# Linear attention ahead of two expert layers: two sets of PSUM banks and a new order of TensorE's work

### Which function is being tuned?

```python
# q, k, v: (2, 8, 768, 64); lam: one decay per head
for b in range(nb):                                  # blocks of 64 positions
    intra = einsum('bhic,bhjc->bhij', qb, kb) * Dmask         # lam ** (i - j), lower triangle
    intra = einsum('bhij,bhjd->bhid', intra, vb)
    inter = einsum('bhid,bhde->bhie', qb * lam_pow, kv_state)
    out[:, :, sl] = intra + inter
    kv_state = lam_block * kv_state + einsum('bhsd,bhse->bhde', kb * rev_pow, vb)
x = out as (1536 tokens, 512)
x = (silu(x @ w_gate) * (x @ w_val)) @ w_out         # width 1536
out = gate_w * (relu(x @ w1[e]) @ w2[e])             # e = argmax of the router's logits
```

### What was edited?

Each tile uses the set of banks of its parity, and there are four `pt` tiles in place of two. TensorE's order becomes: state product, key-value product, scores of the next tile, value product of this tile. The value product goes through the heads in order, so that the two halves of the bank alternate. The first two tiles, whose state is zero, have no state product and no fading, and their new state is a plain copy; the last two have no key-value product and no state update. The decay table is made in 4 operations of 128x512 instead of 8 of 128x128. TensorE does 8 products on the identity matrix at the start. VectorE takes `xl` of a tile after the weighing of the next one, and the splits of the first two weight chunks move behind the loop over the tiles. The hardware loops over the tiles are written out.

```diff
@@ -124,10 +126,11 @@
         rowpow = sb("rowpow", [P, H], F32, region1)
         rowinv = sb("rowinv", [P, H], F32, region1)
         key_decay = sb("key_decay", [P, H, 1], F32, region1)
+        scaled = sb("scaled", [P, 2, NPAIR, CH], F32, region1)
         decay = sb("decay", [P, 2, NPAIR, CH], F32, region1)
         qs = [sb(f"qs{i}", [P, NPAIR, CH], F32, region1) for i in range(2)]
         kd = [sb(f"kd{i}", [P, H, D], F32, region1) for i in range(2)]
-        pt = [sb(f"pt{i}", [P, NPAIR, CH], F32, region1) for i in range(2)]
+        pt = [[sb(f"pt{i}_{z}", [P, NPAIR, CH], F32, region1) for z in range(2)] for i in range(2)]
         state = [sb(f"state{b}", [P, NPAIR, P], F32, region1) for b in range(B)]
         faded = [sb(f"faded{b}", [P, NPAIR, P], F32, region1) for b in range(B)]
         region1.close()
...
@@ -243,10 +249,14 @@
         def att_part(s, part):
             return stage[s][:, part * DM:(part + 1) * DM]
 
+        def token_cols(n):
+            first = n % 2 * S + n // 2 * CH
+            return slice(first, first + CH)
+
         def expert_bufs(par):
             return ((ewh0, ewl0), (ewh1, ewl1))[par]
 
-        S_EVEN, O_BANK, K_BANK = 0, 2, 3
+        S_BANK, O_BANK, K_BANK = (0, 4), (2, 6), (3, 7)
         GATE_BANK, VAL_BANK, ROUTE_BANK, ROWS_BANK = 4, 5, 6, 7
         RANK_COL = GTT * 2 * E
         Y_BANK, H_BANK, T_BANK = 0, 4, 6
...
@@ -353,26 +362,39 @@
             pool.wait_ge(pair_step, 8)
             pool.wait_ge(pool_setup, 7)
 
-            with pool.Fori(0, NT // 4) as i:
-                for s in range(4):
-                    n = i * 4 + s
-                    pool.wait_ge(landed[s], i * 16 + 16)
-                    pool.wait_ge(pt_ready, n * 2)
-
-                    nc.gpsimd.tensor_tensor(qs[s % 2][:, :, :], att_part(s, 1).rearrange("p (a i) -> p a i", a=NPAIR),
-                                            powers[:, H:H + NPAIR, 1:1 + CH], ALU.mult)
-                    pool.wait_ge(key_ready, 1)
-                    pool.wait_ge(kv_landed[s], i * 16 + 16)
-                    nc.gpsimd.tensor_tensor(
-                        kd[s % 2][:, :, :].rearrange("p (a z) d -> p z a d", z=2),
-                        att_part(s, 2).rearrange("p (a z d) -> p z a d", a=NPAIR, z=2),
-                        key_decay[:, :, :].rearrange("p (a z) o -> p z a o", z=2).broadcast_to([P, 2, NPAIR, D]),
-                        ALU.mult).then_inc(qk_ready, 1)
-                    pool.wait_ge(state_ready, n * 2)
-                    nc.gpsimd.tensor_tensor(faded[s % 2][:, :, :], state[s % 2][:, :, :],
-                                            powers[:, H:H + NPAIR, P:P + 1].broadcast_to([P, NPAIR, P]),
-                                            ALU.mult).then_inc(faded_ready, 1)
-
+            def keys(n):
+                s = n % 4
+                pool.wait_ge(kv_landed[s], n // 4 * 16 + 16)
+                pool.wait_ge(key_ready, 1)
+                if n >= 2:
+                    pool.wait_ge(kv_ready, n - 1)
+                nc.gpsimd.tensor_tensor(
+                    kd[n % 2][:, :, :].rearrange("p (a z) d -> p z a d", z=2),
+                    att_part(s, 2).rearrange("p (a z d) -> p z a d", a=NPAIR, z=2),
+                    key_decay[:, :, :].rearrange("p (a z) o -> p z a o", z=2).broadcast_to([P, 2, NPAIR, D]),
+                    ALU.mult).then_inc(kd_ready, 1)
+
+            def queries(n):
+                s = n % 4
+                pool.wait_ge(landed[s], n // 4 * 16 + 16)
+                if n >= 4:
+                    pool.wait_ge(inter_done, n - 3)
+                nc.gpsimd.tensor_tensor(qs[n % 2][:, :, :], att_part(s, 1).rearrange("p (a i) -> p a i", a=NPAIR),
+                                        powers[:, H:H + NPAIR, 1:1 + CH], ALU.mult).then_inc(qs_ready, 1)
+
+            def fade(n):
+                pool.wait_ge(state_ready, 2 * (n - 1))
+                nc.gpsimd.tensor_tensor(faded[n % 2][:, :, :], state[n % 2][:, :, :],
+                                        powers[:, H:H + NPAIR, P:P + 1].broadcast_to([P, NPAIR, P]),
+                                        ALU.mult).then_inc(faded_ready, 1)
+
+            for n in range(NT):
+                if n < LAST_STATE:
+                    keys(n)
+                if n >= 2:
+                    queries(n)
+                if 2 <= n < LAST_STATE:
+                    fade(n)
 
             pool.wait_ge(o_ready, NT)
             nc.gpsimd.memset(ones[:, :], 1.0)
...
@@ -487,49 +509,67 @@
         def _(pe):
             mm = nc.tensor.matmul
 
-            def attention_tile(i, s):
-                n = i * 4 + s
-                b = s % 2
+            def scores(n):
+                s = n % 4
                 kt = att_part(s, 0).rearrange("p (a j) -> p a j", a=NPAIR)
                 qt = att_part(s, 1).rearrange("p (a j) -> p a j", a=NPAIR)
-                v = att_part(s, 3)
-                pe.wait_ge(landed[s], i * 16 + 16)
-                pe.wait_ge(pt_ready, n * 2)
-
+                pe.wait_ge(landed[s], n // 4 * 16 + 16)
+                if n >= 2:
+                    pe.wait_ge(pt_ready, 2 * (n - 1))
                 for a in range(NPAIR):
                     for z in range(2):
-                        last = mm(bank[:, S_EVEN + z, a * CH:(a + 1) * CH], kt[z * D:(z + 1) * D, a, :],
+                        last = mm(bank[:, S_BANK[n % 2] + z, a * CH:(a + 1) * CH], kt[z * D:(z + 1) * D, a, :],
                                   qt[z * D:(z + 1) * D, a, :], start=True, stop=True)
                 last.then_inc(scores_ready, 1)
-                pe.wait_ge(kv_landed[s], i * 16 + 16)
-                pe.wait_ge(qk_ready, n + 1)
-                pe.wait_ge(state_ready, n * 2)
-                pe.wait_ge(xl_ready, n)
-
+
+            def from_state(n):
+                pe.wait_ge(qs_ready, n - 1)
+                pe.wait_ge(state_ready, 2 * (n - 1))
+                pe.wait_ge(xl_ready, n - 1)
                 for a in range(NPAIR):
-                    mm(bank[:, O_BANK, a * CH:(a + 1) * CH], state[b][:, a, :], qs[s % 2][:, a, :],
-                       start=(a == 0), stop=False, skip_group_check=True)
-
+                    last = mm(bank[:, O_BANK[n % 2], a * CH:(a + 1) * CH], state[n % 2][:, a, :], qs[n % 2][:, a, :],
+                              start=(a == 0), stop=False, skip_group_check=True)
+                last.then_inc(inter_done, 1)
+
+            def to_state(n):
+                v = att_part(n % 4, 3)
+                pe.wait_ge(kd_ready, n + 1)
+                pe.wait_ge(kv_landed[n % 4], n // 4 * 16 + 16)
+                if n >= 2:
+                    pe.wait_ge(state_ready, 2 * (n - 1))
                 for a in range(NPAIR):
                     for z in range(2):
                         h = 2 * a + z
-                        last = mm(bank[z * D:(z + 1) * D, K_BANK, a * D:(a + 1) * D], kd[s % 2][:, h, :],
+                        last = mm(bank[z * D:(z + 1) * D, K_BANK[n % 2], a * D:(a + 1) * D], kd[n % 2][:, h, :],
                                   v[:, h * D:(h + 1) * D], start=True, stop=True)
                 last.then_inc(kv_ready, 1)
 
-                for z in range(2):
-                    pe.wait_ge(pt_ready, n * 2 + z + 1)
-                    for a in range(NPAIR):
+            def within(n):
+                v = att_part(n % 4, 3)
+                pe.wait_ge(kv_landed[n % 4], n // 4 * 16 + 16)
+                pe.wait_ge(pt_ready, 2 * n + 2)
+                for a in range(NPAIR):
+                    for z in range(2):
                         h = 2 * a + z
-                        last = mm(bank[z * D:(z + 1) * D, O_BANK, a * CH:(a + 1) * CH],
-                                  v[:, h * D:(h + 1) * D], pt[z][:, a, :],
-                                  start=False, stop=True, skip_group_check=True)
+                        last = mm(bank[z * D:(z + 1) * D, O_BANK[n % 2], a * CH:(a + 1) * CH],
+                                  v[:, h * D:(h + 1) * D], pt[n % 2][z][:, a, :],
+                                  start=(n < 2 and a == 0), stop=True, skip_group_check=True)
                 last.then_inc(o_ready, 1)
 
+            pe.wait_ge(pool_setup, 4)
+            for _ in range(WARM):
+                mm(bank[:, K_BANK[1], 0:P], ident[:, :], ident[:, :], start=True, stop=True)
             pe.wait_ge(pool_setup, 7)
-            with pe.Fori(0, NT // 4) as i:
-                for s in range(4):
-                    attention_tile(i, s)
+            scores(0)
+            scores(1)
+            for n in range(NT):
+                if n >= 2:
+                    from_state(n)
+                if n < LAST_STATE:
+                    to_state(n)
+                if 1 <= n < NT - 1:
+                    scores(n + 1)
+                within(n)
 
             def gate_val(g, f):
 
...
@@ -629,9 +669,10 @@
                         gate_val(g + 1, 0)
                     out_product(g, f)
 
-            pe.wait_ge(xl_ready, NT - 1)
```

(91 more changed lines are left out.)

### What did one profiled run look like?

How to read it: one execution, slowest core, us unless ns; L and a number is a source line. 1 busy time by engine, 2 the same in 40 slices (tenths; PEclk the granted TensorE clock), 3 DMA queues, 4 the chain that set the end, 5 groups by cost and what they waited for, 6 DMA issues and landing times. The chain is left out here.

```text
span 604.2 us, 9045 instructions
## 1 busy us (share of the span) xinstructions
PE 561.4 (93%) x3322; PEld 479.0 (79%) x3322; DVE 324.1 (54%) x529; ACT 225.4 (37%) x349; POOL 106.6 (18%) x139
## 2 busy tenths in 40 slices
PE   5888899999999999999999999659999999999991
PEld 4777788888877888887888887459999999998991
DVE  7556644455455554446456665326665665666510
ACT  1112333233352433226334554225455554554410
POOL 6666400000000000000000010240324224134101
PEclk9999899999999999999999999959999999999996
DMA  7666433332233232332232545444656657463000
GB/s 279 210 209 201 154 114 105 104 98 75 90 106 121 77 132 104 104 104 68 106 139 100 186 152 208 80 112 149 239 172 243 212 185 260 176 223 125 23 1 33
DMA packets 20492, 84.30 MB, mean 140 GB/s; under 512 B 5100, under 2 KB 5100, under 8 KB 16880
## 3 DMA queue, kind: packets, MB, share of 16 engines
q1 hardware_dynamic: 15088, 71.34, 34.4%
q0 software_dynamic: 4224, 10.50, 6.1%
q10 hardware_dynamic: 1152, 2.10, 0.9%
HBM read 78.67 MB, written 7.35 MB: 142 GB/s over the span
## 5 line engine op out<-in xcount | busy, mean ns | idle before, releaser
L856 DVE TENSOR_TENSOR ewl<-stage,ewh 128x1024 fp32r<-128x1024 f32 x64 | 78.1, 1224 | 23.4 <-ACT ewh L724 22.9
L544 PE MATMUL bank<-xh,gvh 128*128 (+1 forms) x288 | 77.3, 391 | 0.0
L544 PE MATMUL bank<-xh,gvl 128*128 (+1 forms) x288 | 77.0, 390 | 0.0
L544 PE MATMUL bank<-xl,gvh 128*128 (+1 forms) x288 | 77.0, 389 | 0.0
L944 DVE TENSOR_TENSOR sig<-bank,sig 128x512 f32<-128x512 f32 x36 | 24.9, 692 | 85.3 <-ACT sig L760 85.3
L724 ACT ACTIVATE ewh<-stage 128x1024 fp32r<-128x1024 f32 x64 | 67.0, 1052 | 1.6 <-DMA stage<-expert_w 1.6
L544 PEld LDWEIGHTS bank<-xh,gvh 128*128 128x128 f32 x288 | 54.2, 189 | 11.4 <-issue 0.3
L544 PEld LDWEIGHTS bank<-xl,gvh 128*128 128x128 f32 x288 | 54.1, 188 | 11.2
L544 PEld LDWEIGHTS bank<-xh,gvl 128*128 128x128 f32 x288 | 54.1, 188 | 11.2
L822 ACT ACTIVATE ehh<-bank 128x256 fp32r<-128x256 f32 x64 | 24.6, 384 | 93.5 <-PE bank L676 92.9
L922 DVE TENSOR_TENSOR gvl<-stage,gvh 128x1024 fp32r<-128x1024 f32 x36 | 44.6, 1239 | 26.2 <-ACT woh L724 26.1
(11 more groups left out here) (134 smaller groups left out, 886.8 us busy)
## 6 DMA issues: line engine op xcount, KB each, us to landing
stage<-expert_w SPq DMA_DIRECT2D x28, 1024.0 KB, 5.0
stage<-mlp_w SPq DMA_DIRECT2D x36, 768.0 KB, 4.3
stage<-attn_in SPq DMA_DIRECT2D x24, 512.0 KB, 4.7
stage<-expert_w POOLq DMA_DIRECT2D x8, 512.0 KB, 5.7
x_rows<-x ACTq DMA_DIRECT2D x8, 256.0 KB, 3.3
x_rows<-x SPq DMA_DIRECT2D x4, 256.0 KB, 2.3
out<-ys,idx_now POOLq DMA_INDIRECT x16, 4.0
gx<-x_rows,idx_now POOLq DMA_INDIRECT x14, 3.5
```

The source lines that it names most:

```text
L544: last = mm(bank[:, where, :], wt[:, k, :], (xh, xl)[x][:, k, bass.ds(g * GT, GT)], start=(at == 0), stop=(at == 3 * KD - 1))
L856: V.tensor_tensor(dst, src, high.bitcast(F32), ALU.subtract).then_inc(inc, 1)
```

### How long did it take before?

| what | before |
|---|---|
| time, median of 3 (lowest to highest) | 604.36 us (604.26 to 604.59) |
| the profiled execution: its span | 604.2 us |
| TensorE busy over the span | 561.4 us (93%) |
| first score product starts | 5.66 us |
| decay table on VectorE (L894), 8 operations | 3.76 us, from 7.86 us |
| start of the dense layer's first product (L544) | 71.19 us |
| TensorE busy, 75 to 120 us | 45.00 of 45.00 us |

### Faster or slower?

Change in run time: -2.6%.

The changed kernel takes 588.30 us (median of 4 runs, 587.55 to 591.59) where the kernel before, run beside it, takes 604.48 us. The ratio is 0.9736, with a 95% interval of 0.97 to 0.9771. The profiled execution has a span of 587.3 us, against 604.2 us before.

A forecast was written before the change was run, and what follows sets the result against it. The prediction took the attention stage to be bound by TensorE with one short wait per tile. Terms of 5.5 + 2.6 + 0.5 + 3.3 = 11.9 us, plus alternation, led to 604.3 less 12.5: 591.8 us, between 588 and 595.5.

The forecast's parts named there:

- the wait of 0.66 us a tile: Attention loop: TensorE waits for the xl subtraction that frees the one output bank; nine tiles without it give 5.5 us.
- every other chain has a tile of slack: Attention loop: with two bank sets ScalarE copy, VectorE and GpSimd have a tile of slack, so about 4.2 us a tile.
- the alternation of the halves: Value product: alternating halves of the bank, as the 0.51 us key-value product does, may give another 1 us or more.
- the start gives about 2 us: First tiles: two drop the 1.06 us state product, half a microsecond hidden; earlier tables move tile 0's value product some 0.5.
- the last tile gives 3.3 us: Last attention tile: from 8.12 us to about 2.5 of work plus some 2 waiting for the first weight split.
- the two key-value products that were counted elsewhere: Two tiles without the 0.51 us key-value product; with two lacking the state product, 3.1 us, half a microsecond hidden.
- all of it reaches the end: After attention: dense layers keep TensorE busy without gaps, so the whole gain arrives; 604.3 less 12.5 is 591.8 us.
- a lost clock could turn the gain: Dense layers: the wait before them halves the clock for the first 32 us, giving 608 us; chance of slower 0.03.

### Why was the prediction right in its direction and too small?

**The forecast.** It was 591.8 us, between 588 and 595.5; the measured time is 588.30 us. A gain of 12.5 us was forecast and 16.2 us came. The measured time lies 0.3 us inside the lower edge. The main cause of the gain is that a tile of the attention falls from 4.84 to 3.82 us in eight tiles, 8.18 us of the 16.9. TensorE no longer waits for the single output bank, some 0.64 us a tile, and the value product alternates between the two halves of the bank, 0.44 us a tile less 0.10 that the key-value product loses. The first two and the last two tiles gain the rest. By stretches the forecast's terms come to about 2.7 us for the start, 4.9 for the eight tiles, 4.3 for the end and 0.6 for the alternation; measured were 5.00, 8.18 and 3.73 us, with the alternation in them. So two terms were too small and one was too large.

**That the wait of 0.66 us a tile belongs to the one output bank, and goes with a second one: right.** The forecast put nine such waits at 5.5 us; nine times 0.66 is 5.9, and the nine measured before the change sum to 5.8. A second output bank alone, in the kernel before, brought a tile from 4.84 to 4.21 us and the end of the attention from 71.19 to 62.44 us. With the second bank taken out of the changed kernel, the wait came back as 1.51 us in each of ten tiles, and the time rose to 0.9955 of the kernel before.

**That every other chain has a tile of slack: right for the changed kernel, but two output banks alone do not give it.** In the changed kernel TensorE is busy in 30.56 of 30.56 us over eight tiles. With the second bank and the alternating halves in the kernel before, whose VectorE takes xl ahead of the next weighing, a tile took 3.99 us, and the value product started 0.05 us after the weighing was done. The change turns that order round and also gives the scores and the new state a second bank; VectorE's new order was not tried alone. Putting the scores ahead is not what makes the slack: with them back behind the value product a tile took 3.67 us, less than 3.82. The 1.29 us of weighing then stand beside 1.09 and 0.51 us of other products; only the last two tiles, which lack the 0.51 us, wait 0.39 us each.

**The term that was mis-sized most is the alternation of the halves.** The prediction gave it "another 1 us or more in all" and counted 0.6 us of it. It measures 0.44 us a tile between the two traces (1.46 to 1.02 us), 3.5 us over the eight tiles; 0.8 us of that goes back where the scores instead of the value product follow the key-value product (0.61 instead of 0.51 us a tile). With the old order of the halves put back alone, the value product took 1.51 us instead of 1.02, a tile 4.31 us, and the kernel 0.9817 of the time before instead of 0.9736, 4.9 us more. The number could be read from the profile: before the change, the key-value product, which alternates, took 0.51 us for 512 columns, while the value product took 1.46 us for 1024. The Trainium skill (TensorEngine Tiling (Array Packing), Key Properties) says that tiles of the array work independently, so that weight loads and products in different ones can run at once; products of 64 output rows on alternating halves agree with that, 1.02 against 1.51 us.

**That the start gives about 2 us: too small, and for other reasons than it said.** The stretch up to the third tile's state product is 5.00 us shorter, of which the forecast had the wait of the third tile, 0.64 us, among its nine. The first value product did not move at all (12.67 and 12.69 us), since the tables end only 0.27 us sooner, at 11.35 us instead of 11.62, and the product now waits for both weighed halves rather than one. What is shorter comes behind it: 8.62 us from there to the third tile's state product became 3.60. The second tile's scores, now done during the wait, its wait for the output bank and its state product took 2.90 us there. The first value product gives way to the next product 1.04 us sooner and the second 0.44 us, and 0.72 us more goes where the third tile waited for the bank. Part of this is the speed of the products behind that wait, which ran slowly before (the first value product took 2.00 us) and at full speed now (1.09 us). Whether the 8 early products on the identity matrix bring that is open: without them these products ran slowly and the third tile's state product started 2.03 us later, but they ran slowly also in two kernels that have the early products.

**That the last tile gives 3.3 us, with some 2 us of waiting for the first weight split coming in: the wait is right, 2.05 us, and the gain was too large.** The forecast let the last tile fall from 8.12 us to 2.5 us of work and 2 us of waiting. The 2.5 us are its state product and its value product (1.06 and 1.46 us); its scores, 1.16 us, only move ahead and were left out. With them the last tile now takes 1.09 + 1.09 + 1.09 + 2.05 = 5.32 us. The stretch from the state product of the eleventh tile to the dense layers fell from 11.16 to 7.43 us, by 3.73. About 1.0 us of it is the two key-value products that were counted elsewhere and 0.9 us the alternation, which leaves 1.8 us for this term: the wait of 2.52 us and 1.4 us of slow products behind it are gone, and 2.05 us have come in.

**That all of it reaches the end: right within a microsecond or two.** Attention is 16.91 us shorter and the span 16.9. The dense layers took 1.42 us longer, by products at half the clock right behind the wait, the gather of token rows for the first expert 0.52 us longer, and the rest of the execution 1.93 us less. These last two are of the size by which such stretches differ between executions (22.6 to 24.4 us for the gather over eight traces), so no cause is claimed for them, and that they cancel the 1.42 us is luck.

**That a lost clock could turn the gain: the mechanism came, the size did not.** The forecast's strongest way to the other side was a clock at half for the first 32 us of the dense layers. It says that this costs 16 us more than is gained, but its 608 us are 591.8 and 16, so 3.5 us more than is gained. No trace stands behind the 32 us; the slow stretch that came lasted some 3.4 us. The granted clock of the dense layers' first microseconds in the changed kernel reads 0.76, 0.50, 0.89 and then 1.00, in stretches of 2 us; 0.50 is 1.2 GHz of 2.4. The dense layers took 304.5 us with it, against 302.8 to 302.9 us in five of the experiments: 1.6 us, not 16.

### What carries over to other kernels?

When a loop on TensorE waits for a bank to be emptied, a second bank is the thing to try first, alone; reordering the products without it can make the wait longer (1.51 us instead of 0.66 here), and with it the order of the products mattered by 0.15 us a tile in favour of the old one. Where products fill only half of the output partitions, go through them so that the halves alternate, and read what it is worth from a product of the same kind that already does. Once TensorE has no gap, look at which engine's order comes next, and at the hand-over to the next stage: 2.05 us of waiting for a weight split remain here.

### What did the runs show of the hardware beyond that?

**The clock of TensorE does not follow from the length of a wait alone.** A wait of 2.05 us ahead of the dense layers is in the changed kernel and in the one without early products. In the first the clock fell to half behind it, in the second it did not (first products 1.17, 1.08, 1.08, 1.07 us). The same holds at the start. In the changed kernel the products after the wait for the first weighing ran at full speed. In the same kernel with the halves apart, whose products up to there are the same and whose wait is as long (2.46 against 2.47 us), they ran at half for about 3 us, and so they did in the one with one output bank, behind 2.60 us. The windows view of the one with the halves apart (TensorE alone: busy us, granted clock, DMA share, GB/s):

```profile
12.00:14.00 2.00, 1.49 (x20) 0.91 0.93 381
14.00:16.00 2.00, 2.00 (x24) 0.50 0.31 96
16.00:18.00 2.00, 2.00 (x24) 0.74 0.89 303
```

Each is one execution, so a comparison of two variants by the start or by the hand-over carries a chance of 1.5 to 3 us. By the Trainium skill (TensorE: Matmul & The Clock Gate, Part 1) the number of slow products at a kernel's start differs between runs of one kernel. No kernel here has two traces, but these three kernels, which issue the same work up to that wait, differ in that way. The granted clock reads 1.00 in the first microseconds of the kernel before, where score products took 2.08 us instead of 1.16; at the start of a trace the time of an instruction tells more than that column.

**VectorE and GpSimd hold each other up when both read two operands from SBUF.** In the timeline of VectorE in the changed kernel, the two steps of the decay table have the same shape and differ by a factor of two:

```profile
7.08 0.68 DVE L932 TENSOR_TENSOR scaled<-powers,rowinv 128x512 f32<-128x512 f32 x1
...
7.79 1.42 DVE L937 TENSOR_TENSOR decay<-scaled,tri 128x512 f32<-128x512 f32 x1
...
9.14 0.68 DVE L932 TENSOR_TENSOR scaled<-powers,rowinv 128x512 f32<-128x512 f32 x1
...
9.85 1.50 DVE L937 TENSOR_TENSOR decay<-scaled,tri 128x512 f32<-128x512 f32 x1
```

The two slow ones start while one of GpSimd's key products is running, from 7.33 to 8.67 us and from 9.75 to 10.80 us:

```profile
7.33 1.34 POOL L371 TENSOR_TENSOR kd<-stage,key_decay 128x512 f32<-128x512 f32 x1 [0.63 <-DVE key_decay L928]
...
9.75 1.05 POOL L371 TENSOR_TENSOR kd<-stage,key_decay 128x512 f32<-128x512 f32 x1 [1.09 <-DMA stage<-attn_in]
```

In the kernel with the scores behind the value product the second slow step came out the other way. It started 0.15 us ahead of GpSimd's product and took 0.69 us, and GpSimd's took 1.46 us instead of 1.05:

```profile
9.72 0.69 DVE L937 TENSOR_TENSOR decay<-scaled,tri 128x512 f32<-128x512 f32 x1
...
9.87 1.46 POOL L371 TENSOR_TENSOR kd<-stage,key_decay 128x512 f32<-128x512 f32 x1 [1.33 <-DMA stage<-attn_in]
```

So here the operation that started second paid. The tables of that kernel ended at 10.41 us instead of 11.35, and its first value product started at 11.76 us instead of 12.69.

That is why 4 operations instead of 8 brought the tables only 0.27 us forward: they take 4.28 us of VectorE in place of 3.76. What there is of a saving comes from `key_decay` ahead of them, whose 1.07 us before, beside GpSimd's query product, are 0.17 us now. The Trainium skill (GPSIMD Engine Reference, Specifications) says that GpSimd shares its SBUF interfaces with VectorE, with contention for instructions with two SBUF inputs; the traces agree. No kernel was run with GpSimd kept still at the tables.

**A gather far behind the change spreads the times.** In the profiled executions of the two kernels made from the one before, the expert stage took 197.7 and 198.1 us, against 191.3 to 193.3 us in the six others, with waits of 3.38 and 4.14 us for the third expert's gathered rows, where the kernels before and after wait 0 and 0.32 us. Those rows are fetched by GpSimd only after the first expert's stores have landed. Why it comes in these two is open. Their times spread by 6.5 and 8.6 us from execution to execution, those of the changed kernel by 4.0, and their medians show 3.7 and 1.5 us of the 8.75 and 8.35 us that the attention gains in the traces.
